# Eight weight loads move from SyncE's queue to ScalarE's, and GpSimd waits for r one product later

## The chip, the cores and the metric

The kernel runs on one core of a Trainium2 chip. The metric is the device time of one execution in microseconds; the median of three executions of the kernel before is 396.96 us (393.19 to 398.29).

## The reference, cut to what matters

Three layers follow each other on 4 x 768 tokens: a linear attention with decay, a soft mixture of experts, and a feed-forward layer.

```python
for t in range(S):                                   # attention, B=4, H=8, S=768, D=48
    cur = einsum('bhd,bhe->bhde', u[None] * kt, vt)
    y[:, :, t] = einsum('bhd,bhde->bhe', rt, state + cur)
    state = w[None, :, :, None] * state + einsum('bhd,bhe->bhde', kt, vt)
...
logits = x @ phi                                     # experts, x 3072 x 384, phi 384 x 32, E=8
d = softmax(logits, over tokens); slot_input = (d.T @ x).reshape(E, 4, 384)
slot_out[e] = relu(slot_input[e] @ w1[e]) @ w2[e]    # w1[e] 384 x 1024, w2[e] 1024 x 384
x = softmax(logits, over slots) @ slot_out
h = x @ w_in                                         # 384 x 2048, then ELU, then w_out 2048 x 384
```

All inputs and the output are float32. The weights w1 of all eight experts are 12.6 MB and are first used after the attention has ended.

## The kernel before, in words

The attention is cut into 6 chunks of 128 positions. One chunk of one batch entry is a unit, so there are 4 units in a chunk and 24 in all (`un = 4 * c + b`). The term with `u` is a number for each position and head, `bonus = sum over d of r * u * k`; it stands on the diagonal of the score matrix.

Every engine has its own program and waits on semaphores. For one unit the work goes round like this:

- SyncE (`load_chunk`) issues the loads. A load of k, r or v covers two batch entries (`g` is 0 or 1) of one chunk and is three DMAs (L376, L377, L378) of 1024, 512 and 512 pieces of 192 bytes. For each half of a chunk (c, g) it waits for `y_done` and loads v, waits for `bonus_ready`, `k_scaled` and `k_turned` and loads k of the next chunk, waits for `r_turned` and loads r of the next chunk. In chunks 1 to 4 it then issues one DMA of w1 (L402): two thirds of the rows of one expert, 1 MB in rows of 8 KB. The remaining thirds of experts 2 to 7 are six DMAs of 0.5 MB in the last chunk, those of experts 0 and 1 are loaded at the start. All of this is one queue in program order.
- GpSimd (`scale_chunk`) computes, two units ahead of TensorE, `k_nat = k * table` (L529), then in `products` `k * u` (L538) and `k * u * r` (L540), in place in `k_raw`, and then the decayed state (L567) of the current unit.
- VectorE sums `k * u * r` to `bonus` (L1028), and in its order behind that adds the state (L1100), scales the turned r into `r_pair` (L1035), copies x (L1047) and masks scores (L1041).
- ScalarE (`attend_chunk` of the block `scalar`) copies y out of PSUM (L1289), copies the turned k (L1277), and writes the diagonals of the unit two ahead (L1283, eight instructions) once `bonus_ready` has come.
- TensorE turns k, r and y (L603, L696), and multiplies: key times value (L667), scores (L643), values (L686), state (L656), and in the first two units of each chunk the logits (L703, L709).

The loads of chunk c + 1 are asked for while chunk c runs. r of a pair of units is read by TensorE (L603) and by GpSimd (L540). Behind the attention follow the slots (L725), the experts (L826, L846), and a feed-forward stage of more than a thousand matmuls that keeps TensorE busy to the end.

TensorE's four middle chunks are a hardware loop (`chunks`); the other engines' attention code is written out (`attention`), and so is SyncE's. Before the attention ScalarE's queue has issued loads too: the first k, u and v.

In `products` the order is:

```python
pool.wait_ge(r_loaded[b // 2], LOADED * (un // B + 1))
pool.wait_ge(k_scaled, un + 1)
pool.tensor_tensor(... k_raw * u_sets ...).then_inc(ru_done, 1)        # L538
pool.wait_ge(ru_done, un + 1)
pool.tensor_tensor(... k_raw * r_raw ...).then_inc(ruk_done, 1)        # L540
```

Of the kernel before, what the change touches and what calls it, by code (L numbers as in the profile page):

```python
# [29 lines left out]
def wait_for(eng, sem, value):  # L30

    if isinstance(value, int) and value <= 0:
        return
    eng.wait_ge(sem, value)


def attention_moe_ffn_kernel(nc, r, k, v, w, u, phi, w1, w2, w_in, w_out, out):
    B, H, S, D = r.shape
    DM = H * D
    SLOTS = phi.shape[1]  # L40
    E = w1.shape[0]
# [8 lines left out]
    KD = DM // P  # L50
# [9 lines left out]
    with ExitStack() as ctx:  # L60
# [6 lines left out]
        def place(name, shape, dt):  # L67
            n = 4
            for s in shape[1:]:
                n *= s  # L70
            t = nc.alloc_sbuf_tensor_at(name, shape, dt, offset=cursor[0])
            cursor[0] += (n + 31) // 32 * 32
            return t
# [53 lines left out]
        w1_sb = place("w1_sb", [P, E * KD, F1], F32)  # L127
# [96 lines left out]
        def sem(name):  # L224
            return ctx.enter_context(nc.semaphore(name))
# [3 lines left out]
        r_loaded = [sem(f"r_loaded{g}") for g in range(2)]  # L229
# [6 lines left out]
        w1_loaded = sem("w1_loaded")  # L236
# [97 lines left out]
        w1_dram = w1.rearrange("e (p c) f -> e p c f", p=P)  # L334
# [7 lines left out]
        LOADED = 3 * 16  # L342
# [6 lines left out]
        def move_G(eng, n, j):  # L349
            eng.dma_start(G_T[j * GW:(j + 1) * GW, n * BANK:(n + 1) * BANK].bitcast(F32),  # L350
                          G_parts[(n - 1) * GW:n * GW, j % 2, :].bitcast(F32)).then_inc(G_moved[n], 16)
# [5 lines left out]
        def chunks(eng, body):  # L357

            body(0, True, False)
            with eng.Fori(1, CHUNKS - 1) as c:  # L360
                body(c, False, False)
            body(CHUNKS - 1, False, True)

        def attention(body):

            for c in range(CHUNKS):
                body(c, c == 0, c == CHUNKS - 1)
# [4 lines left out]
        def load(eng, out, x, c, g, loaded):  # L372

            bs, t0 = slice(2 * g, 2 * g + 2), c * P
            even, odd = (x[rev, bs].rearrange("b t i d -> t b i d") for rev in range(2))
            eng.dma_start(out[:, 0, bs, :, 0:D], even[t0:t0 + P]).then_inc(loaded[g], 16)  # L376
            eng.dma_start(out[0:HP, 1, bs, :, 0:D], odd[t0 + HP:t0 + P]).then_inc(loaded[g], 16)  # L377
            eng.dma_start(out[HP:P, 1, bs, :, 0:D], odd[t0:t0 + HP]).then_inc(loaded[g], 16)  # L378


        w_halves = [(slice(two * HP, two * HP + HP),
                     wcol[two * HP:two * HP + HP, :].rearrange("p (e two rev) -> p two rev e", two=2, rev=2)[:, two])
# [5 lines left out]
        @block.sync  # L388
        def _(sp):
            def load_r(c, g):  # L390
                load(sp, r_raw, r_dram, c, g, r_loaded)

            def load_k(c, g):
                load(sp, k_raw, k_dram, c, g, k_loaded)

            def load_v(c, g):
                load(sp, v_sb, v_dram, c, g, v_loaded)

            def load_w1(experts, thirds):

                for e in experts:
                    sp.dma_start(w1_sb[:, e * KD + thirds.start:e * KD + thirds.stop, :], w1_dram[e][:, thirds, :]  # L402
                                 ).then_inc(w1_loaded, 16)

            def load_chunk(c, first, last):


                for g in range(2):
                    un = c * B + 2 * g
                    if un > 0 and not (last and g == 1):  # L410
                        sp.wait_ge(y_done, un)
                        load_v(c + g, 1 - g)
                    if not last:
                        sp.wait_ge(bonus_ready, un + 2)
                        sp.wait_ge(k_scaled, un + 2)
                        sp.wait_ge(k_turned, un + 2)
                        load_k(c + 1, g)
                        sp.wait_ge(r_turned, un + 2)
                        load_r(c + 1, g)
                    if not first and not last:  # L420
                        load_w1([2 * (c - 1) + g], slice(0, 2))
                    if last and g == 0:
                        load_w1(range(2, E), slice(2, KD))

            sp.wait_ge(cleared, 1)
            for half in range(2):
                sp.dma_start(wcol[half * HP:half * HP + D, :], w_cols, allow_slow_non_contiguous=True
                             ).then_inc(w_loaded, 16)
            load_r(0, 0)
            load_k(0, 1)  # L430
            load_r(0, 1)
            load_v(0, 1)
            load_w1(range(2), slice(2, KD))
            sp.wait_ge(cleared, 3)
            for half in range(2):
                for two in range(2):
                    sp.dma_start(phi_sb[half * HP:half * HP + D, 2 * two:2 * two + 2], phi_rows[half, two]
                                 ).then_inc(phi_loaded, 16)
            attention(load_chunk)

            def load_w2(e):
                sp.dma_start(w2_sb[e][:, :, :], w2_dram[e]).then_inc(w2_loaded[e], 16)


            sp.wait_ge(bonus_ready, UNITS)
            sp.wait_ge(r_turned, UNITS)
            load_w2(0)
            sp.wait_ge(kv_done, UNITS - B)
            sp.wait_ge(k_turned, UNITS)
            sp.wait_ge(A_done, UNITS)  # L450
            load_w2(1)
            sp.wait_ge(y_done, UNITS)
            load_w2(2)
            sp.wait_ge(x_used, 1)
            load_w2(3)
            sp.wait_ge(x_used, 2)
            load_w2(4)
            sp.wait_ge(h_done, 1)
            load_w2(5)
            load_w2(6)  # L460
            sp.wait_ge(h_done, 2)
            load_w2(7)
            for n, cols in enumerate((slice(0, BANK), slice(BANK, F2))):
                sp.dma_start(w_in_sb[:, :, cols], w_in_dram[:, :, cols]).then_inc(w_in_loaded[n], 16)
            sp.wait_ge(so_done, 1)
            for n in range(W_OUT_PIECES):
                part = slice(n * KF2 // W_OUT_PIECES, (n + 1) * KF2 // W_OUT_PIECES)
                sp.dma_start(w_out_raw[:, part, :], w_out_dram[:, part, :]).then_inc(w_out_loaded[n], 16)

            sp.wait_ge(G_parts_ready, 2)
            for n in range(1, F2 // BANK):
                for j in range(2 if n == 1 else GROUPS):
                    move_G(sp, n, j)

            def store_group(i, first, last):
                for b in range(B):
                    sp.wait_ge(out_ready, i * B + b + 1)
                    sp.dma_start(out_dram[b, bass.ds(i * P, P)], out_sb[:, b]).then_inc(stored[b], 16)  # L480

            chunks(sp, store_group)
            for b in range(B):
                sp.wait_ge(stored[b], 16 * CHUNKS)
# [3 lines left out]
        def _(pool):  # L488
# [44 lines left out]
            def products(un):  # L533

                b = un % B
                pool.wait_ge(r_loaded[b // 2], LOADED * (un // B + 1))
                pool.wait_ge(k_scaled, un + 1)
                pool.tensor_tensor(k_raw[:, :, b], k_raw[:, :, b], u_sets, ALU.mult).then_inc(ru_done, 1)  # L538
                pool.wait_ge(ru_done, un + 1)
                pool.tensor_tensor(k_raw[:, :, b], k_raw[:, :, b], r_raw[:, :, b, :, 0:D], ALU.mult).then_inc(ruk_done, 1)  # L540


# [730 lines left out]
        def _(act):  # L1273
# [5 lines left out]
            def diagonals(un, i, two):  # L1279
                act.wait_ge(bonus_ready, un + 1)  # L1280
                wait_for(act, y_done, un - 1)
                for h in range(two, H, 2):
                    m = act.activation(scores[:, i, h, :], ident if h < H // 2 else ident_swap, ACT.Copy,  # L1283
                                       scale=bonus[:, i, h:h + 1])
                m.then_inc(diag_done, 1)
# [26 lines left out]
            def attend_chunk(c, first, last):  # L1312
                for b in range(B):
                    un, i = c * B + b, b % 2
                    if not (last and b == B - 1):
                        y_to_sbuf(un, b)
                    if last and b == 1:
                        early_exponentials()
                    if last and b == 2:
                        exponentials_to_sbuf()  # L1320
                    if not (last and b >= 2):
                        k_to_sbuf(un + 2)
                        diagonals(un + 2, i, 0)
                        diagonals(un + 2, i, 1)

            def early_exponentials():
                act.wait_ge(top_ready, 1)
# [136 lines left out]
```

## Time and profile before

| | us |
|---|---|
| median of 3 executions | 396.96 |
| profiled execution, its own time | 397.75 |
| span of the profiled execution | 396.0 |
| TensorE matmul busy | 376.7 |
| VectorE busy | 267.1 |
| ScalarE busy | 219.8 |
| GpSimd busy | 106.1 |
| mean granted TensorE clock | 0.991 |

The span runs from the first to the last recorded instruction; the execution's own time is 1.75 us longer. The attention takes about the first 125 us, the slots and experts go on to about 160 us, and the rest is the feed-forward stage. A busy share is an average over stages: what is idle on an engine counts only where another one waits for it.

### The profile page before, as it was taken

Reading aid. Unit: us, or ns where it says so; the run is one execution under the profiler, and the core shown is the slowest. Engines: PE = TensorE matmul, PEld = TensorE weight load, DVE = VectorE, ACT = ScalarE, POOL = GpSimd, SP = SyncE. Lnnn points to the kernel's source line nnn. Section 1 sums busy time; section 2 is a strip of 40 time slices with the busy share of each in tenths; the row PEclk is TensorE's granted clock in tenths of the full one; section 3 lists DMA queues with packets and bytes.
Section 4 is the critical chain, followed back from the end, with each engine's and each line's share of the span. In section 5 each row is a group of like instructions: output and inputs, shape, how many; then the busy total and the mean of one; then the engine's idle time right before and its main releaser. Section 6 shows DMA issues by size and latency. Waiting matters only on the chain.

```text
span 396.0 us, 11438 instructions
## 1 busy us (share of the span) xinstructions
PE 376.7 (95%) x4373; PEld 335.6 (85%) x4373; DVE 267.1 (67%) x513; ACT 219.8 (55%) x498; POOL 106.1 (27%) x136
## 2 busy tenths in 40 slices
PE   5988999999968999999999999999999999999997
PEld 3877889898856454389999999999999999999996
DVE  3787778886754730499966776677766776677671
ACT  2686778787773121478664446444654465455541
POOL 5887778777750000256400000000000000000000
PEclk9899999999998999999999999999999999999999
DMA  9978899998999989940001002000200020002002
GB/s 171 227 136 164 211 230 233 240 248 208 257 354 424 413 318 398 402 109 2 0 30 52 2 0 79 0 0 0 79 0 0 0 79 0 0 0 81 1 2 79
DMA packets 87280, 51.80 MB, mean 131 GB/s; under 512 B 77776, under 2 KB 83024, under 8 KB 85200
## 3 DMA queue, kind: packets, MB, share of 16 engines
q1 hardware_dynamic: 82816, 50.26, 42.9%
q10 hardware_dynamic: 4432, 1.11, 1.4%
q8 instruction: 19, 0.31, 0.3%
q14 instruction: 13, 0.11, 0.1%
HBM read 45.86 MB, written 4.72 MB: 128 GB/s over the span
## 4 chain that ended last, share of the span: by engine, by line
PE 78%; SPq 8%; DMA 4%; POOL 3%; issue 3%; DVE 3%; ACT 0%; POOLq 0%; DVEq 0%
PE psum L976 17%; PE psum L978 17%; PE psum L977 16%; PE psum L911 6%; DMA r_raw<-in_r_dram 4%; SPq L376 3%; PE psum L846 3%; PE psum L603 3%; PE psum L826 3%; SPq L377 2%; PE psum L643 2%; PE psum L686 2%; SPq L378 2%; POOL k_raw L540 2%; PE psum L656 1%
## 5 line engine op out<-in xcount | busy, mean ns | idle before, releaser
L978 PE MATMUL psum<-w_out_hi,elu_lo 128*128 128x384 f32 x372 | 125.8, 338 | 0.0
L976 PE MATMUL psum<-w_out_hi,elu_hi 128*128 128x384 f32 x372 | 125.7, 338 | 0.0
L977 PE MATMUL psum<-w_out_lo,elu_hi 128*128 128x384 f32 x372 | 125.3, 337 | 0.0
L1403 ACT ACTIVATE exp_h<-psum 128x512 f32<-128x512 f32 x96 | 57.6, 600 | 97.6 <-PE psum L911 97.4
L1249 DVE SCALAR_TENSOR_TENSOR elu<-psum,neg_part 128x512 f32<-128x512 f32 x96 | 66.3, 690 | 57.0 <-ACT neg_part L1390 57.0
L977 PEld LDWEIGHTS psum<-w_out_lo,elu_hi 128*128 128x128 f32 x372 | 69.8, 188 | 3.9
L976 PEld LDWEIGHTS psum<-w_out_hi,elu_hi 128*128 128x128 f32 x372 | 70.4, 189 | 0.0
L978 PEld LDWEIGHTS psum<-w_out_hi,elu_lo 128*128 128x128 f32 x372 | 69.9, 188 | 0.0
L1241 DVE TENSOR_TENSOR elu_lo<-elu,elu_hi 128x512 fp32r<-128x512 f32 x96 | 67.0, 698 | 0.6
L1283 ACT ACTIVATE scores<-ident_wide,bonus 128x128 f32<-128x128 f32 x192 | 58.8, 390 | 6.0 <-DVE bonus L1028 5.8
L1390 ACT ACTIVATE neg_part<-exp_h 128x512 f32<-128x512 f32 x96 | 60.1, 627 | 1.7 <-DVE elu L1249 1.3
L1041 DVE COPY_PREDICATED scores<-mask,psum 128x512 f32<-128x512 uint32 x48 | 33.2, 736 | 18.9 <-PE psum L643 17.8
L1262 DVE CAST elu_hi<-elu 128x512 fp32r<-128x512 f32 x96 | 43.2, 450 | 0.6
L911 PE MATMUL psum<-c_T,G_T 128*128 (+1 forms) x96 | 37.5, 396 | 0.2 <-DVE G_T L1228 0.2
L686 PE MATMUL psum<-scores,v_sb 64*64 64x128 f32 (+1 forms) x768 | 26.3, 247 | 2.3 <-issue 1.9
L643 PE MATMUL psum<-r_pair,k_pair 48*64 48x128 f32 (+1 forms) x768 | 21.2, 245 | 6.6 <-DVE r_pair L1035 3.6
L584 POOL TENSOR_TENSOR w_out_lo<-w_out_raw,w_out_hi 128x384 fp32r<-128x384 f32 x16 | 17.6, 1104 | 32.4 <-ACT w_out_hi L1385 32.4
L529 POOL TENSOR_TENSOR k_nat<-k_raw,k_table 128x384 f32<-128x384 f32 x23 | 23.2, 1008 | 9.4 <-PE psum L667 7.0
L686 PEld LDWEIGHTS psum<-scores,v_sb 64*64 64x64 f32 x768 | 22.9, 135 | 3.3 <-issue 3.3
L538 POOL TENSOR_TENSOR k_raw<-k_raw,u_row 128x384 f32<-128x384 f32 x22 | 22.2, 1007 | 11.2 <-DMA r_raw<-in_r_dram 9.2
L643 PEld LDWEIGHTS psum<-r_pair,k_pair 48*64 48x64 f32 x768 | 18.7, 133 | 7.5 <-issue 7.4
L540 POOL TENSOR_TENSOR k_raw<-k_raw,r_raw 128x384 f32<-128x384 f32 x22 | 22.1, 1006 | 1.7
(156 smaller groups left out, 409.4 us busy)
## 6 DMA issues: line engine op xcount, KB each, us to landing
w<-in_moe_w_dram SPq DMA_DIRECT2D x8, 1536.0 KB, 9.7
w_sb<-in_moe_w_dram SPq DMA_DIRECT2D x8, 1024.0 KB, 5.9
out_dram<-out_sb SPq DMA_DIRECT2D x24, 192.0 KB, 1.9
w_sb<-in_moe_w_dram SPq DMA_DIRECT2D x8, 512.0 KB, 6.4
w_out_raw<-in_moe_w_out_dram SPq DMA_DIRECT2D x4, 768.0 KB, 15.9
r_raw<-in_r_dram SPq DMA_DIRECT2D x12, 192.0 KB, 3.2
r_raw<-in_r_dram SPq DMA_DIRECT2D x24, 96.0 KB, 3.6
w_in_sb<-in_moe_w_in_dram SPq DMA_DIRECT2D x1, 2304.0 KB, 17.2
```

The source lines that it names most:

```text
L643: m = pe.matmul(ps_A[two][e0:e0 + HP, a, cols], k_pair[rows, i, a, e0:e0 + HP], r_pair[rows, i, a, cols], start=True, stop=True, skip_grou ...
L686: m = pe.matmul(ps_y[e * HP:e * HP + HP, two, q * P + cols.start:q * P + P], v_sb[rows, q, b, 2 * e + two, :], scores[rows, i, h, cols], s ...
L911: pe.matmul(banks[4 + f % RING][:, :], G_T[:, f * P:(f + 1) * P], c_T[:, bass.ds(i * BANK, BANK)], start=True, stop=True).then_inc(ffn_don ...
L976: pe.matmul(acc, hi, w_out_hi[:, f, :], start=(f == 0), stop=False)
L977: pe.matmul(acc, hi, w_out_lo[:, f, :], start=False, stop=False)
L978: m = pe.matmul(acc, lo, w_out_hi[:, f, :], start=False, stop=(f == KF2 - 1))
L1241: dve.tensor_tensor(elu_lo[:, f % RING, :], elu[:, f % 2, :], elu_hi[:, f % RING, :].bitcast(F32), ALU.subtract).then_inc(lo_done, 1)
L1249: dve.scalar_tensor_tensor(out=elu[:, f % 2, :], in0=banks[4 + f % RING][:, :], scalar=0.0, in1=neg_part[:, f % 2, :], op0=ALU.max, op1=AL ...
L1262: dve.tensor_copy(elu_hi[:, f % RING, :], elu[:, f % 2, :]).then_inc(hi_done, 1)
L1283: m = act.activation(scores[:, i, h, :], ident if h < H // 2 else ident_swap, ACT.Copy, scale=bonus[:, i, h:h + 1])
L1390: act.activation(neg_part[:, f % 2, :], exp_h[:, f % 2, :], ACT.Relu, bias=1.0, scale=-1.0).then_inc(neg_ready, 1)
L1403: act.activation(exp_h[:, f % 2, :], banks[4 + f % RING][:, :], ACT.Exp).then_inc(exp_done, 1)
```

## The change

Two things are moved, and nothing is added or dropped. The eight DMAs of w1 that belong to chunks 1 to 4 are issued by ScalarE instead of SyncE, one behind the diagonals in the first and the third unit of each chunk. The eight DMAs at the start and in the last chunk stay with SyncE. And in `products` GpSimd waits for r between its two products, no longer ahead of both.

```diff
+        def load_w1(eng, experts, thirds):
+            for e in experts:
+                eng.dma_start(w1_sb[:, e * KD + thirds.start:e * KD + thirds.stop, :], w1_dram[e][:, thirds, :]
+                              ).then_inc(w1_loaded, 16)
...
-            def load_w1(experts, thirds):
-
-                for e in experts:
-                    sp.dma_start(w1_sb[:, e * KD + thirds.start:e * KD + thirds.stop, :], w1_dram[e][:, thirds, :]
-                                 ).then_inc(w1_loaded, 16)
...
                         sp.wait_ge(r_turned, un + 2)
                         load_r(c + 1, g)
-                    if not first and not last:
-                        load_w1([2 * (c - 1) + g], slice(0, 2))
                     if last and g == 0:
-                        load_w1(range(2, E), slice(2, KD))
+                        load_w1(sp, range(2, E), slice(2, KD))
...
             def products(un):
 
                 b = un % B
-                pool.wait_ge(r_loaded[b // 2], LOADED * (un // B + 1))
                 pool.wait_ge(k_scaled, un + 1)
                 pool.tensor_tensor(k_raw[:, :, b], k_raw[:, :, b], u_sets, ALU.mult).then_inc(ru_done, 1)
                 pool.wait_ge(ru_done, un + 1)
+                pool.wait_ge(r_loaded[b // 2], LOADED * (un // B + 1))
                 pool.tensor_tensor(k_raw[:, :, b], k_raw[:, :, b], r_raw[:, :, b, :, 0:D], ALU.mult).then_inc(ruk_done, 1)
...
                         diagonals(un + 2, i, 0)
                         diagonals(un + 2, i, 1)
+                    if not first and not last and b % 2 == 0:
+                        load_w1(act, [2 * (c - 1) + b // 2], slice(0, 2))
```

## Rows read from the trace of the kernel before

**Rows 1.** The page's chain that ended last: shares of the span by engine.

```profile
PE 78%; SPq 8%; DMA 4%; POOL 3%; issue 3%; DVE 3%; ACT 0%; POOLq 0%; DVEq 0%
```

**Rows 2.** Timeline of TensorE: start, length, operation, count, idle before and its releaser.

```profile
29.06 0.90 PE L643 MATMUL psum<-r_pair,k_pair 48*64 48x128 f32 x32 [0.99 <-DVE r_pair L1035]
...
36.81 0.56 PE L686 MATMUL psum<-scores,v_sb 64*64 64x128 f32 x15 [1.38 <-issue]
...
67.90 0.65 PE L667 MATMUL psum<-v_sb,k_nat 128*48 128x48 f32 x16 [0.16 <-issue]
...
85.09 0.58 PE L667 MATMUL psum<-v_sb,k_nat 128*48 128x48 f32 x16 [0.16 <-issue]
...
92.65 0.33 PE L709 MATMUL psum<-ident_wide,logits_now 128*128 128x128 f32 x1 [0.62 <-DVE state_sum L1100]
...
95.14 0.56 PE L667 MATMUL psum<-v_sb,k_nat 128*48 128x48 f32 x16 [0.22 <-DMA v_sb<-in_v_dram]
...
102.93 0.90 PE L643 MATMUL psum<-r_pair,k_pair 48*64 48x128 f32 x32 [0.94 <-DVE r_pair L1035]
...
112.87 0.90 PE L643 MATMUL psum<-r_pair,k_pair 48*64 48x128 f32 x32 [1.31 <-DVE r_pair L1035]
...
119.97 0.70 PE L643 MATMUL psum<-r_pair,k_pair 48*64 48x128 f32 x23 [2.97 <-issue]
```

**Rows 3.** Timeline of SyncE's queue, chunks 2 to 4: start and length of an issue.

```profile
71.06 2.41 SPq L376 DMA_DIRECT2D k_raw<-in_k_dram  x1
...
77.27 0.62 SPq L402 DMA_DIRECT2D w_sb<-in_moe_w_dram  x1
...
80.03 2.53 SPq L376 DMA_DIRECT2D k_raw<-in_k_dram  x1
...
89.90 3.22 SPq L376 DMA_DIRECT2D k_raw<-in_k_dram  x1
...
99.89 2.37 SPq L376 DMA_DIRECT2D k_raw<-in_k_dram  x1
...
103.06 0.64 SPq L378 DMA_DIRECT2D k_raw<-in_k_dram  x1
```

**Rows 4.** Windows: stretch, busy time of each engine, PE clock, DMA share, GB/s.

```profile
85.00:95.00 10.00, 9.21 (x249) 8.20 (x249) 7.41 (x17) 7.15 (x22) 7.24 (x9) 1.00 0.88 215
...
93.00:94.00 1.00, 1.00 (x44) 1.00 (x48) 0.86 (x3) 1.00 (x5) 0.86 (x2) 1.00 0.18 32
...
109.00:138.00 29.00, 24.41 (x378) 16.19 (x380) 17.21 (x43) 11.94 (x32) 5.80 (x6) 0.94 1.02 398
138.00:142.00 4.00, 4.00 (x40) 1.41 (x36) 3.12 (x3) 0.60 (x1) 0.00 (x0) 1.00 0.56 192
```

**Rows 5.** Timeline of GpSimd, where it waited for r.

```profile
25.64 1.00 POOL L538 TENSOR_TENSOR k_raw<-k_raw,u_row 128x384 f32<-128x384 f32 x1 [1.07 <-DMA r_raw<-in_r_dram]
...
99.42 1.01 POOL L538 TENSOR_TENSOR k_raw<-k_raw,u_row 128x384 f32<-128x384 f32 x1 [1.44 <-DMA r_raw<-in_r_dram]
100.50 1.00 POOL L540 TENSOR_TENSOR k_raw<-k_raw,r_raw 128x384 f32<-128x384 f32 x1
...
109.45 1.01 POOL L538 TENSOR_TENSOR k_raw<-k_raw,u_row 128x384 f32<-128x384 f32 x1 [2.07 <-DMA r_raw<-in_r_dram]
```

**Rows 6.** Timeline of VectorE, the sum behind the second product.

```profile
101.53 0.55 DVE L1028 TENSOR_REDUCE bonus<-k_raw 128x8 f32<-128x384 f32 x1 [1.27 <-POOL k_raw L540]
```

**Rows 7.** Timelines of ScalarE and of both issuing queues.

```profile
5.66 0.76 ACTq L378 DMA_DIRECT2D v_sb<-in_v_dram  x1
...
77.21 0.59 ACT L1289 COPY y_T<-psum 128x512 f32<-128x512 f32 x1 [0.17 <-PE psum L686]
78.26 0.59 ACT L1277 COPY k_pair<-psum 128x512 f32<-128x512 f32 x1 [0.47 <-PE psum L603]
...
5.77 1.70 SPq L378 DMA_DIRECT2D k_raw<-in_k_dram  x1
```

**Rows 8.** The moved rows of G, by line: issue durations in ns, minimum, median, maximum.

```profile
L350 ACTq DMA_DIRECT2D G_T<-G_parts x2: 621/742/864, 170.0 to 170.7; - x2
```

More of the change, by code:

```diff
@@ L432, in _ @@
             load_v(0, 1)
-            load_w1(range(2), slice(2, KD))
+            load_w1(sp, range(2), slice(2, KD))
             sp.wait_ge(cleared, 3)
```

## The prediction

> **What bounds the kernel now.** I read the chain of waits first. Of the 396.0 us, 78% are TensorE and 8% are SyncE's queue [rows 1]. TensorE is the bound nearly everywhere. A change in loading is worth only what TensorE stands idle in the attention for late data. So I went to TensorE's timeline and took every gap there.
>
> The gaps are few [rows 2]. One of 0.99 us, at 28 us, waits for `r_pair`. Between 68 and 91 us there is nothing but 0.16 us twice. Then come 0.62 us at 92, 0.22 at 95, 0.94 at 102 and 1.31 at 112, and all of these end on VectorE or on a DMA. Two more, 1.38 us at 35 and 2.97 us at 117, have the releaser "issue": TensorE waited for nothing that the profile shows. I put them aside until the end.
>
> What is behind the late gaps? The one at 102: r lands, GpSimd starts `k * u` at 99.42 after 1.44 us of idleness, then `k * u * r` at 100.50 [rows 5], then VectorE sums the bonus at 101.53 after 1.27 us of idleness [rows 6], and behind that sum, in VectorE's order, stands the `r_pair` for which TensorE waits. At 109.45 the same happens with 2.07 us of idleness on GpSimd. So r comes too late, and late by more each time.
>
> Why? In SyncE's queue a normal issue takes 0.64 us and that of w1 takes 0.62. But the first DMA of k behind each w1 takes 2.41, 2.53, 3.22 and 2.37 us [rows 3]. Something holds the queue there until the big transfer is through. The ends of these four issues are 73.47, 82.56, 93.12 and 102.26 us, so one half chunk costs SyncE 9.09, 10.56 and 9.14 us, 9.60 on average. TensorE needs (85.09 - 67.90) / 2 = 8.60 us [rows 2]. The stream of loads is thus slower than TensorE by about 1 us in each half, it falls behind from 60 us on, and it uses up its lead at about 91 us. That is the picture the gaps give.
>
> Are the DMA engines themselves full? The share over 85 to 95 us is 0.88, and in one microsecond, 93 to 94, it is 0.18 with 32 GB/s [rows 4]. That is the end of the longest held issue (93.12): the engines ran dry behind SyncE. So it is the queue that sets the stream's rate, at least in part.
>
> **The reordered wait.** GpSimd's `k * u` takes 1.0 us and starts 1.08 us ahead of the next product [rows 5]. Where GpSimd stood idle for r by 1.07 us or more, the second product now starts when r lands, and the bonus comes 1.0 to 1.08 us earlier. Where it did not wait, nothing changes. This adds no instruction and no wait. Queued behind the moved wait are only `k * u * r` and what followed it before.
>
> In chunk 0 this is a single case (25.64 us) and the gap of 0.99 us behind it goes: **1.0 us**. The bounds: 0, if the gap of 1.38 us at 35 grows by as much, and 1.0. I take 1.0, since the rows show no reason for the former.
>
> **The moved issues.** SyncE loses eight issues of 0.62 us, about 0.66 with the pause behind each (an estimate from the rows around them). I cost the rest of the half from the rows: nine issues of 0.66 are 5.9 us, and a held issue of 2.4 to 3.2 us instead of 0.66 adds 1.8 to 2.6, so 7.7 to 8.5 us if the hold stays as it is, against TensorE's 8.60. If the hold goes with w1, it is about 6 us. In both cases SyncE is no longer slower than TensorE, and it waits again for `y_done`. The stream then keeps the lead that it has at 60 us, and r lands before GpSimd is ready. The late gaps then go: 0.62 + 0.22 + 0.94 + 1.31 = **3.1 us**. The bounds are 0, if the loads stay as late as they are and the reordering gains nothing there, and 3.1. The reordering alone covers 1.08 us of it, whatever happens to the stream.
>
> The Trainium skill ("DMA: Bandwidth & Descriptors", section "Issuing engines are not separate DMA queues") says that DMAs from different engines run on the same 16 DMA engines and that a second issuer saves only the sequencer's issue time. By that rule alone the hold stays and 8 x 0.66 us of SyncE's time go, the upper of my two cases. The 0.18 share at 93 us speaks for more than that.
>
> **What ScalarE pays.** One issue in every second unit. Its nearest rows are 0.76 us at 5.66 [rows 7] and 0.62 to 0.86 us for the two in the feed-forward stage [rows 8]. It falls between the last diagonal of one unit and the copy of y in the next. There ScalarE waits 0.17 us for y and then 0.47 us for the turned k [rows 7], together 0.64 us. So an issue of 0.62 is covered, and one of 0.86 shifts the next diagonals by 0.2 us. I take 0, as the row of the same stage and the same kind of load, 0.76, leaves 0.1 us. The bounds are 0 and 8 x 0.22 = 1.8 us, and if an issue were held as k's is, much more (a rival below). Without this cover, eight issues would cost 5 to 7 us.
>
> Against a held issue on ScalarE: at 5.66 us its queue issued in 0.76 us while SyncE's was held for 1.70 us from 5.77 on [rows 7].
>
> **What carries through.** From 109 to 138 us the DMA engines are full, then 0.56 busy for 4 us while SyncE waits for the experts' first product [rows 4]. That leaves 1.8 us of reserve ahead of it, and the weights behind it are asked for by TensorE's progress, so they move with it. The loads of the last chunk also come earlier, as SyncE is no longer behind. I carry all of the gain to the end.
>
> **Sum.** 1.0 + 3.1 = 4.1 us of gaps. I keep 0.5 us for a gap that remains or moves, so 3.6 us. The profiled execution took 397.75 us, 0.79 above the median of 396.96. So 394.2 on its own scale, and **393.4 us** as a median.
>
> **Rivals.**
>
> 1. *The stream stays as slow.* The hold ends when w1 is through, whoever issued it, and the engines, not the queue, set the rate. For it: shares near 1 in other stretches. Against it: 0.88 and the dry microsecond. Then only the reordering gains: 1.0 + 1.1 = 2.1 us, 395.6 on the profile's scale, 394.9 as a median.
>
> 2. *w1 overtakes r.* In SyncE's queue w1 stood behind r. ScalarE's w1 leaves when the diagonals are done, near the end of the half, when r may be under way. The held issues show what a w1 does to others: about 2 us beyond the normal. r then lands about 2 us later, takes back what the queue gained and the 1.08 us of reordering in the late halves, and only chunk 0's 1.0 us stays: 396.0. For it: w1's issue at 77.27 stood right behind r's, and ScalarE came to its new place at 77.21, with the copy of y [rows 3, 7]. Against: SyncE will issue r up to 2 us earlier. The Trainium skill (the same page, "Queues, rings and completion order") says that a DMA engine takes turns between queues packet by packet; by that rule w1 does get in beside r rather than behind it, and no row here shows two loaded queues in the attention.
>
> 3. *Slower: ScalarE's issue is held.* The engine waits in order, and behind it stand the y copy, the k copy and eight diagonals. If each of the eight issues took 2.4 us, as k's do, then 2.4 - 0.64 = 1.76 us of each would be left, 14.1 us in all. No row says how much of it VectorE and TensorE can take up, so I take the middle between none and all, 7.0 us reaching TensorE. Less 4.1 it is 2.9 us slower than before, 399.9; with nothing taken up 10.0 us slower, 407.0. With the middle it turns to a loss from an issue of 0.64 + 2 x 4.1 / 8 = 1.7 us on. Against it stands the row at 5.66 us.
>
> 4. *Better: the unexplained gaps shrink too.* 1.38 and 2.97 us, if they depend on a full DMA queue. Half of each gives 2.2 us more, 391.2.
>
> **Chances.** Forecast 0.52, rival 1 0.17, rival 2 0.13, rival 3 0.08, rival 4 0.10. 2% is 7.9 us, about what a measurement can tell from no change. All cases but the upper half of rival 3 (0.04) and an extreme of rival 4 lie within it: faster 0.03, same 0.93, slower 0.04. For the range I take 390.0 (rival 4 with a us more) to 398.5 (rival 2, and the upper part of the 393.19 to 398.29 in which unchanged runs lie); rival 3 is left out from its middle on.
>
> **What would show it.** Right: the first issue of k in each half takes under 1.5 us; SyncE waits for `y_done` before v in chunks 3 to 5; GpSimd's second product, not its first, waits for r, and for less than 0.5 us; TensorE's gaps at 92 to 112 us are gone; the span is near 392.4. Wrong: w1 issues on ScalarE above 1 us, with diagonals behind them late; or r landing as late as before after a w1; or the gain made at 112 us given back in a longer "issue" gap at 117 us or in a wait for weights at 160 us.

## The result and the profile after

The changed kernel is slower, by less than 2%. Its median was 400.19 us (398.70 to 401.57) against 395.66 us for the kernel before beside it, a ratio of 1.0138 with an interval of 1.0077 to 1.0198. A second comparison, with 12 runs against 32, gave 398.96 against 397.80 us and 1.0055, 1.0020 to 1.0089. Both intervals share 1.008 to 1.009; by the two ratios the loss is 2 to 5.5 us. Ratios leave out the few executions that fell in a slower state of the chip, and can lie up to 0.3% beside the quotient of the two medians. I had forecast 393.4 us and a gain.

The profiled execution took 398.84 us with a span of 397.1, only 1.1 above the one before: it is among the quickest of the changed kernel, set beside one of the kernel before that took longer than its median. So I read from it where time is lost, not how much. Line numbers of TensorE, VectorE and ScalarE are two lower than before, and L538 is now GpSimd's second product.

First the page's shares of the chain, which answer [rows 1]:

```profile
PE 75%; SPq 10%; DMA 6%; DVE 3%; issue 2%; POOL 2%; ACT 0%; POOLq 0%; DVEq 0%
```

TensorE lost 3 points of it, SyncE's queue and the DMAs gained 4. Then TensorE's timeline of the changed kernel, which answers [rows 2]:

```profile
35.35 0.56 PE L684 MATMUL psum<-scores,v_sb 64*64 64x128 f32 x15 [1.10 <-issue]
...
49.36 0.56 PE L665 MATMUL psum<-v_sb,k_nat 128*48 128x48 f32 x16 [0.27 <-issue]
57.45 0.33 PE L707 MATMUL psum<-ident_wide,logits_now 128*128 128x128 f32 x1 [1.06 <-DVE state_sum L1098]
...
95.03 0.33 PE L707 MATMUL psum<-ident_wide,logits_now 128*128 128x128 f32 x1 [1.08 <-DVE state_sum L1098]
...
112.70 0.66 PE L601 MATMUL psum<-ident_wide,r_raw 128*128 128x128 f32 x4 [1.08 <-DMA r_raw<-in_r_dram]
...
121.12 1.22 PE L641 MATMUL psum<-r_pair,k_pair 48*64 48x128 f32 x23 [1.87 <-issue]
```

The gap of 0.99 us at 28 us is gone and the row that stood at 36.81 stands at 35.35, 1.5 us earlier. From 57 us on the late gaps have not gone but come earlier, and there are more of them: ten of 0.2 us or more with a releaser, 5.7 us in all, where four with 3.1 us were read before. The last row stands at 121.12 where it stood at 119.97. Between 50 and 121 us TensorE thus lost 2.6 us against the kernel before.

Next, what SyncE's queue did [rows 3] and when ScalarE's queue issued w1:

```profile
72.99 0.56 SPq L376 DMA_DIRECT2D k_raw<-in_k_dram  x1
...
75.59 0.66 SPq L377 DMA_DIRECT2D r_raw<-in_r_dram  x1
76.29 1.72 SPq L378 DMA_DIRECT2D r_raw<-in_r_dram  x1
78.06 2.04 SPq L376 DMA_DIRECT2D v_sb<-in_v_dram  x1
80.14 2.13 SPq L377 DMA_DIRECT2D v_sb<-in_v_dram  x1
...
83.06 0.56 SPq L376 DMA_DIRECT2D k_raw<-in_k_dram  x1
...
87.28 3.29 SPq L376 DMA_DIRECT2D v_sb<-in_v_dram  x1
...
92.11 0.56 SPq L376 DMA_DIRECT2D k_raw<-in_k_dram  x1
...
97.86 3.62 SPq L377 DMA_DIRECT2D v_sb<-in_v_dram  x1
...
102.27 0.56 SPq L376 DMA_DIRECT2D k_raw<-in_k_dram  x1
```

```profile
74.95 0.40 ACT L1281 ACTIVATE scores<-ident_wide,bonus 128x128 f32<-128x128 f32 x1
75.13 0.33 ACTq L383 DMA_DIRECT2D w_sb<-in_moe_w_dram  x1
75.26 2.14 ACT L1281 ACTIVATE scores<-ident_wide,bonus 128x128 f32<-128x128 f32 x7
```

The hold has not gone with w1. It has moved from k to v and grown: 2.0 and 2.1 us in one half, 3.3 and 3.6 in others. The first issue of k in each half is now 0.56 us, as I had said, and nothing is won by it: from the end of one to that of the next it is 10.07, 9.05 and 10.16 us, 9.76 on average, where [rows 3] gave 9.60. In the last of these SyncE stood waiting for TensorE for 1.4 us; the others hold no such wait. Such a wait shows as a pause ahead of an issue and not in its length, and L377 and L378, which wait for nothing, are held as well: so the hold is no wait for another engine, although the waits view of the kernel before puts 4.6 us of SyncE's time down to VectorE's bonus. And ScalarE issued w1 at 75.13, next to the first of the eight diagonals behind which it stands in the program. The second and third DMA of r went out at 75.59 and 76.29. So w1 came in front of part of r.

Last, GpSimd where it waited longest for r, and the page's landing times of r, in us:

```profile
55.39 1.00 POOL L538 TENSOR_TENSOR k_raw<-k_raw,r_raw 128x384 f32<-128x384 f32 x1 [3.19 <-DMA r_raw<-in_r_dram]
```

```profile
r_raw<-in_r_dram SPq DMA_DIRECT2D x12, 192.0 KB, 5.3
r_raw<-in_r_dram SPq DMA_DIRECT2D x24, 96.0 KB, 5.8
```

The second product waits, as intended, but for up to 3.19 us, behind `k * u`. r takes 5.3 and 5.8 us to land where the page before had 3.2 and 3.6. k is late too: GpSimd waited for it three times, 6.5 us in all, where it was 2.4 us before.

### The profile page after: what moved, and what is told of

Read it like the earlier page. It is cut to its first block, busy times and chain, and to the rows that moved or that the text cites. A ratio compares the mean times of both kernels' runs of the same rounds, so it can differ in the third digit from the quotient of the medians.

```text
span 397.1 us, 11438 instructions
## 1 busy us (share of the span) xinstructions
PE 378.1 (95%) x4373; PEld 336.0 (85%) x4373; DVE 266.3 (67%) x513; ACT 219.7 (55%) x498; POOL 105.7 (27%) x136
## 4 chain that ended last, share of the span: by engine, by line
PE 75%; SPq 10%; DMA 6%; DVE 3%; issue 2%; POOL 2%; ACT 0%; POOLq 0%; DVEq 0%
PE psum L974 17%; PE psum L976 16%; PE psum L975 16%; PE psum L909 5%; DMA r_raw<-in_r_dram 5%; SPq L377 5%; SPq L376 3%; PE psum L844 3%; PE psum L824 3%; SPq L378 2%; PE psum L641 2%; PE psum L601 2%; PE psum L684 2%; DMA k_raw<-in_k_dram 2%; POOL k_raw L538 1%
## 5 line engine op out<-in xcount | busy, mean ns | idle before, releaser
L641 PE MATMUL psum<-r_pair,k_pair 48*64 48x128 f32 (+1 forms) x768 | 22.2, 250 | 3.8 <-issue 1.9
L538 POOL TENSOR_TENSOR k_raw<-k_raw,r_raw 128x384 f32<-128x384 f32 x22 | 22.2, 1008 | 11.4 <-DMA r_raw<-in_r_dram 10.1
L641 PEld LDWEIGHTS psum<-r_pair,k_pair 48*64 48x64 f32 x768 | 19.5, 136 | 5.0 <-issue 4.7
```

The source lines that it names most:

```text
L641: m = pe.matmul(ps_A[two][e0:e0 + HP, a, cols], k_pair[rows, i, a, e0:e0 + HP], r_pair[rows, i, a, cols], start=True, stop=True, skip_grou ...
```

## The experiments

All ratios are to the kernel before, run on the same chip beside them.

**The halves of the change.** First w1's move alone: the changed kernel with this undone.

```diff
+                pool.wait_ge(r_loaded[b // 2], LOADED * (un // B + 1))
                 pool.wait_ge(k_scaled, un + 1)
                 pool.tensor_tensor(... u_sets ...)
                 pool.wait_ge(ru_done, un + 1)
-                pool.wait_ge(r_loaded[b // 2], LOADED * (un // B + 1))
```

> The eight w1 loads on ScalarE's queue as in the changed kernel, GpSimd's wait for r ahead of both products as before. Theory A (w1 on its own queue gets in beside the r load of the same half, which lands about 2 us later): the whole loss sits here, ratio to before 1.015 to 1.025, as the reordering no longer softens it; r lands at 5 to 6 us after its issue where before it was 3.2. Rival B (the later wait in GpSimd is what hurts, by some order that I don't see): ratio 0.99 to 1.00.

Measured: 404.45 us, 1.0199 (1.0161 to 1.0236). The whole loss is here. The timeline of GpSimd in it, at its longest wait for r:

```profile
76.55 1.00 POOL L536 TENSOR_TENSOR k_raw<-k_raw,u_row 128x384 f32<-128x384 f32 x1 [3.99 <-DMA r_raw<-in_r_dram]
```

Its r landed in a median of 3.7 and 4.5 us, less late than I had expected (5 to 6), and its waits in GpSimd for r still came to 20.3 us. The time from issue to landing is thus not the whole of the lateness: where SyncE is behind, r is also asked for late.

Then the wait alone: the kernel before with the inverse of that edit.

> GpSimd waits for r between its two products, all w1 loads on SyncE's queue as before. Theory A: 1 to 2.5 us faster than before, ratio 0.993 to 0.998; the gap of 0.99 us at 28 us is gone and those at 92 to 112 us are shorter by up to 1.08 us. Rival B: as slow as the changed kernel, ratio 1.01 to 1.02. Rival C (the gain in the attention is lost later, in weights that land no earlier): ratio 1.00 with the attention's end 1 to 2 us earlier.

Measured: 396.14 us, 0.9954 (0.9923 to 0.9984). It gains about 2 us, as theory A said. The gap at 28 us is gone, and one of the late gaps is cut from 0.94 to 0.21:

```profile
103.00 0.90 PE L643 MATMUL psum<-r_pair,k_pair 48*64 48x128 f32 x32 [0.21 <-DVE r_pair L1035]
...
110.58 0.66 PE L603 MATMUL psum<-ident_wide,r_raw 128*128 128x128 f32 x4 [1.22 <-DMA r_raw<-in_r_dram]
```

But a new gap of 1.22 us stands in front of the turning of r itself. The moved wait can't help there, as TensorE needs r without GpSimd. Another of 1.11 us, at 85 us, waits for v. All gaps with a releaser from 57 to 121 us are 3.1 us in this trace, as before; what is shorter in their neighbourhood is the "issue" gap at 117 us, 1.05 us where it was 2.97.

**The changed kernel again**, unedited.

> The changed kernel once more, with more runs of both beside it. The first interval was 1.0077 to 1.0198; the two halves alone gave 1.0199 (w1 moved) and 0.9954 (wait moved), whose product is 1.015. Theory A (the halves add up, and the first dominates): ratio 1.008 to 1.018. If they interact, as when the moved wait gives back most of what late r costs: ratio below 1.007.

Measured: 1.0055 (1.0020 to 1.0089), below the product of the halves, 1.015, which the first comparison's 1.0077 to 1.0198 holds. r landed in 5.3 and 5.6 us, as in the first trace. By this run the moved wait gives back more when r is late than when it is not, up to one product, 1.08 us, in each half; by the first one the halves simply add up. That stays open; both times the change is a loss.

**w1 ahead of r in one queue.** The kernel before with w1 and r exchanged:

```diff
                         load_k(c + 1, g)
+                        if not first:
+                            load_w1([2 * (c - 1) + g], slice(0, 2))
                         sp.wait_ge(r_turned, un + 2)
                         load_r(c + 1, g)
-                    if not first and not last:
-                        load_w1([2 * (c - 1) + g], slice(0, 2))
```

> Only SyncE's queue is used, as before, but each w1 load is issued between k and r of its half and no longer behind r. GpSimd as before. Theory A (what counts is that w1's megabyte comes ahead of r): r lands later by about 2.5 us and the time rises by as much as in w1 on ScalarE's queue or more, ratio 1.01 to 1.03. Rival D (it needs two queues): ratio 0.995 to 1.005.

Measured: 400.18 us, 1.0080 (1.0042 to 1.0117). One queue, and a loss all the same. The page's landing times in it, then a gap of TensorE:

```profile
r_raw<-in_r_dram SPq DMA_DIRECT2D x12, 192.0 KB, 5.5
r_raw<-in_r_dram SPq DMA_DIRECT2D x24, 96.0 KB, 5.4
```

```profile
86.14 0.65 PE L603 MATMUL psum<-ident_wide,r_raw 128*128 128x128 f32 x4 [1.08 <-DMA r_raw<-in_r_dram]
```

r is as late as in the changed kernel. That the megabyte is ahead of r is enough for a loss, though not for the 1.01 that theory A asked for at least. And it is less than the 1.0199 of w1 on ScalarE's queue, with GpSimd's wait in its old place in both, so order is not all. Nor does r's landing time tell the loss: 5.5 us here against 3.7 there.

**w1 on ScalarE's queue, later.** From the changed kernel:

```diff
                         y_to_sbuf(un, b)
+                    if not first and not last and b % 2 == 1:
+                        load_w1(act, [2 * (c - 1) + b // 2], slice(0, 2))
...
-                    if not first and not last and b % 2 == 0:
-                        load_w1(act, [2 * (c - 1) + b // 2], slice(0, 2))
```

> As the changed kernel, but ScalarE issues each w1 load one unit later: behind the copy of y in the second and the fourth unit of a chunk, so at the start of the next half, when r has been asked for and mostly moved, and v is asked for next. Theory A (only the moment relative to r matters): r lands again in about 3.5 us, SyncE's long issue is that of v or k, and the time is 2 to 4 us below before, ratio 0.990 to 0.997. Rival D (two loaded queues cost the DMA engines throughput whatever the moment): ratio 1.005 to 1.02, like the changed kernel.

Measured: 406.49 us, 1.0238 (1.0206 to 1.0270), the slowest of all. My theory A had said 0.990 to 0.997, but it wasn't tested cleanly: in chunk 2 ScalarE issued w1 at 70.05 us and SyncE the first DMA of r only at 70.66, so w1 was again ahead of r. Two rows of its TensorE and one of SyncE's queue:

```profile
47.49 0.38 PE L665 MATMUL psum<-v_sb,k_nat 128*48 128x48 f32 x6 [3.25 <-issue]
...
118.13 0.66 PE L601 MATMUL psum<-ident_wide,r_raw 128*128 128x128 f32 x4 [2.58 <-DMA r_raw<-in_r_dram]
```

```profile
65.67 4.26 SPq L377 DMA_DIRECT2D k_raw<-in_k_dram  x1
```

r lands in 3.4 and 3.9 us, but now k is held, by 4.26 us in one issue, and r is asked for late behind it. And the "issue" gap at 47 us is 3.25 us, where it was 0.24 before.

**The same, with w1 kept behind r by a signal.**

```diff
                         load_r(c + 1, g)
+                        if not first:
+                            sp.nop().then_inc(r_asked, 1)
...
                     if not first and not last and b % 2 == 1:
+                        act.wait_ge(r_asked, 2 * (c - 1) + b // 2 + 1)
                         load_w1(act, [2 * (c - 1) + b // 2], slice(0, 2))
```

> As w1 on ScalarE one unit later, with one addition: SyncE signals that it has issued r of the half, and ScalarE waits for that signal before its w1 load. So w1 can never start ahead of r, but v and k of the next half are issued beside it from the other queue. Theory A1 (what hurts is w1 ahead of r): the loss goes, ratio 0.990 to 1.000. Theory A2 (a megabyte holds back whatever small load is beside it, and from a second queue it also gets ahead of v and k): r lands in time but k late, ratio 1.005 to 1.02.

Measured: 401.79 us, 1.0106 (1.0059 to 1.0152). Half of the loss of the version without signal goes. SyncE runs behind TensorE at times while ScalarE follows TensorE, and without the signal w1 then slips in front of r; with it this can't be. What is left lies in the range of theory A2, and outside that of A1: w1 ahead of r was not all that hurt.

**And with v held back until w1 is issued.** From the former:

```diff
                             sp.nop().then_inc(r_asked, 1)
+                            sp.wait_ge(w1_asked, 2 * (c - 1) + g + 1)
...
                         load_w1(act, [2 * (c - 1) + b // 2], slice(0, 2))
+                        act.nop().then_inc(w1_asked, 1)
```

> As w1 on ScalarE behind r, and in addition SyncE waits for ScalarE's signal that w1 has been issued before it issues v of the next half. All loads are asked for in the same order as in the kernel with only GpSimd's wait moved, only w1's come from the other queue. Theory A2 (the order of the loads decides, not the queue): ratio 0.99 to 1.005, near the 0.995 of that kernel; the signal costs up to 0.5 us of a half. Rival D (two loaded queues cost throughput or hold SyncE longer, whatever the order): ratio 1.01 to 1.03.

Measured: 402.75 us, 1.0149 (1.0103 to 1.0194). The order of the loads is that of the kernel with the wait alone, at 0.9954, and it did not bring the time back: theory A2's range ended at 1.005. Its ScalarE once stood waiting for the signal, and the gap in TensorE near 48 us is there:

```profile
92.76 0.59 ACT L1280 COPY k_pair<-psum 128x512 f32<-128x512 f32 x1 [1.55 <-SPq L423]
```

```profile
49.09 0.38 PE L670 MATMUL psum<-v_sb,k_nat 128*48 128x48 f32 x6 [2.70 <-issue]
```

**Its order and moment on SyncE's queue.** From the kernel with the wait alone:

```diff
                         sp.wait_ge(y_done, un)
+                        if 2 * (c - 1) + g > 0:
+                            load_w1([2 * (c - 1) + g - 1], slice(0, 2))
                         load_v(c + g, 1 - g)
...
-                    if not first and not last:
-                        load_w1([2 * (c - 1) + g], slice(0, 2))
```

> GpSimd's wait moved and all loads on SyncE's queue, but each w1 load waits for the start of the next half and is issued there ahead of v, no longer right behind r. Order and moment are those of the kernel in which ScalarE issues w1 in order (ratio 1.0149 [1.0103, 1.0194]); only the queue is another, and ScalarE waits for nothing. Theory A2 (order and moment of the megabyte decide): ratio 1.005 to 1.02, as there, with k late and TensorE's long issue gap near 48 us, where that kernel had 2.70 us against 0.24 before. Rival D (the second queue itself, or ScalarE's waits for the signal, cost what that kernel lost): ratio 0.993 to 1.002, near the wait alone.

Measured: 398.56 us, 1.0043 (1.0007 to 1.0079), between the two theories. The 0.9 points above the wait alone are the moment's; the two intervals don't meet, though they come from two chips. Most of them may be one gap, again of 2.70 us, 2.46 us more than before and 0.6% of the time:

```profile
47.87 0.38 PE L667 MATMUL psum<-v_sb,k_nat 128*48 128x48 f32 x6 [2.70 <-issue]
```

The other 1.1 points of the former version belong to the second queue or to its signals; the two were not separated.

**No w1 pieces in chunks 1 to 4.** From the kernel with the wait alone:

```diff
-                    if not first and not last:
-                        load_w1([2 * (c - 1) + g], slice(0, 2))
...
-            pe.wait_ge(w1_loaded, 16 * 2 * E)
+            pe.wait_ge(w1_loaded, 16 * E)
...
-                                      w1_sb[:, e * KD + c, n * BANK:(n + 1) * BANK],
+                                      w1_sb[:, e * KD + KD - 1, n * BANK:(n + 1) * BANK],
```

> GpSimd's wait moved, and the eight w1 loads of chunks 1 to 4 left out; the experts' first product reads the third that is loaded for all three thirds, with the same instructions. It shows what the attention takes without that traffic. Theory A2: no issue of SyncE in chunks 1 to 4 above 1.5 us, no wait for r or k in the attention, 3 to 5 us below before, ratio 0.987 to 0.993. If late loads are no matter of w1 at all (small pieces of 192 bytes are too slow by themselves): ratio 0.995, as with the wait alone.

Measured: 391.61 us, 0.9870 (0.9831 to 0.9908). This is the time if the eight pieces cost nothing. It computes another result, as two thirds of w1's rows are never loaded. GpSimd's waits in it over the attention, in total, times, and the longest:

```profile
POOL slot_T L570 <- PE psum L684: 11.5, 1, 11.5
POOL k_nat L527 <- PE psum L665: 11.2, 15, 2.0
```

No wait for a DMA is left, and no issue of SyncE from 38 us until the next large loads at 110 us took over 1.4 us. Every late k and r is thus the work of the eight pieces. The windows view of the same 40 us, first before and then here, tells more:

```profile
60.00:100.00 40.00, 38.83 (x1058) 35.30 (x1058) 32.10 (x64) 31.93 (x91) 30.28 (x35) 1.00 0.96 236
60.00:100.00 40.00, 39.68 (x1096) 36.11 (x1097) 32.22 (x66) 33.10 (x97) 33.86 (x39) 1.00 0.78 145
```

The small loads alone keep the DMA engines 0.78 busy, and with w1 it is 0.96. As an estimate from rows: 0.78 of TensorE's 8.60 us a half are 6.7 us, and 1.05 MB at the 398 GB/s of [rows 4] are 2.6 us. Together that is 9.3 us of DMA work in a half for which TensorE needs 8.60, whoever issues it.

**Half the bytes beside r.** From the changed kernel:

```diff
-                    if not first and not last and b % 2 == 0:
-                        load_w1(act, [2 * (c - 1) + b // 2], slice(0, 2))
+                    if not first and not last:
+                        load_w1(act, [2 * (c - 1) + b // 2], slice(b % 2, b % 2 + 1))
```

and the wait for `w1_loaded` counts the eight DMAs more.

> As the changed kernel, but ScalarE issues 0.5 MB of w1 in every unit of chunks 1 to 4 where it had issued 1 MB in every second one: the same bytes, half of them beside r. Theory A (r is late by what of w1 moves beside it): the loss halves, ratio 1.000 to 1.008. Rival D (any w1 traffic from a second queue, wherever it falls, costs the same): ratio 1.010 to 1.018.

Measured: 398.68 us, 1.0013 (0.9981 to 1.0045), and r landed in 4.7 and 4.6 us, between the two kernels. As the first theory said. Its interval overlaps that of the changed kernel on the same chip (1.0020 to 1.0089), so the size of the gain is not settled; the range of rival D is out.

**Cut in two on SyncE's queue**, one half behind r and one between v and k, with GpSimd's wait moved:

```diff
                         load_v(c + g, 1 - g)
+                        if not first and not last:
+                            load_w1([2 * (c - 1) + g], slice(1, 2))
...
-                        load_w1([2 * (c - 1) + g], slice(0, 2))
+                        load_w1([2 * (c - 1) + g], slice(0, 1))
```

Here too the wait for `w1_loaded` counts eight DMAs more.

> GpSimd's wait moved, all loads on SyncE's queue, and each w1 load of 1 MB cut into two of 0.5 MB, one behind r as before and one between v and k. Theory A2 (SyncE is held because the three issues behind a megabyte, 2 us, are shorter than its transfer of 3.5 us): each half fits under the issues behind it, no issue above 1.5 us is left, SyncE's half chunk takes 7.5 to 8.6 us and the time is 2 to 4 us below before, ratio 0.990 to 0.995. Against it: the bytes ahead of k and r are the same over a half, and the piece ahead of k and r brings them 1.5 us later: ratio 0.997 to 1.005.

Measured: 396.68 us, 0.9984 (0.9949 to 1.0019): nothing won. Its GpSimd waited for k, 11.8 us in all, where it was 7.4 us with the wait alone:

```profile
POOL k_nat L531 <- DMA k_raw<-in_k_dram: 11.8, 7, 2.5
```

Holds of 1.3 to 2.1 us stood at r, w1 and v in place of one longer hold, against theory A2, which had none above 1.5. Smaller pieces of the same bytes don't help.

**Fewer pieces in the attention.** With GpSimd's wait moved, one piece of chunk 4, and then both, are issued in the last chunk:

```diff
-                    if not first and not last:
+                    if not first and not last and not (c == CHUNKS - 2 and g == 0):
                         load_w1([2 * (c - 1) + g], slice(0, 2))
                     if last and g == 0:
+                        load_w1([E - 2], slice(0, 2))
                         load_w1(range(2, E), slice(2, KD))
```

> GpSimd's wait moved, all loads on SyncE's queue, and one of the eight w1 pieces, that of the first half of chunk 4, issued in the last chunk ahead of the six remaining thirds. Theory A2 (each piece costs SyncE a held issue of about 2 us, felt once the lead is used up at 90 us): the last waits for k and r in the attention go, 1 to 2 us less than with the wait alone, ratio 0.990 to 0.995. Against it: the DMA engines are full from 109 to 138 us with 1.8 us in reserve, and 1 MB takes 2.5 us there, ratio 0.995 to 1.000.

> As with one piece later, with both pieces of chunk 4 issued in the last chunk. Theory A2 with room behind: 2 to 3 us less than with the wait alone, ratio 0.988 to 0.994. If the reserve behind the attention binds: 5 us more of DMA work there against 1.8 us of reserve, ratio 0.997 to 1.005, with TensorE waiting for w1 at 134 us or for w2 and w_in from 148 us on.

Measured: one piece 394.81 us, 0.9934 (0.9906 to 0.9962); two 395.31 us, 0.9946 (0.9911 to 0.9981). One piece later is the fastest version that computes all, though its interval overlaps that of the wait alone. The second piece brings nothing more, and lies between its two expectations.

## Why the prediction was wrong, point by point

**The step that failed** is the one on the moved issues: "In both cases SyncE is no longer slower than TensorE", from 7.7 to 8.5 us a half if the hold stays and about 6 us if it goes. The upper case did not even fit my own rows: a half had taken SyncE 9.60 us, and 9.60 less the 0.66 of w1 is 8.94, still above TensorE's 8.60. The sum had left out v, whose last issue was held in the kernel before as well, for 1.88 us at 87.91. Both cases also assumed that the hold could not grow. It did, and fell on v: 3.3 and 3.6 us. A half still took SyncE 9.76 us. I had read [rows 3] rightly, that a small load behind w1 is held, but only rival 1, at 0.17, had the DMA engines set the rate. The run with no pieces speaks for that: without the megabyte there is no hold, with it there is one, in whichever order and from either queue, and by the estimate there a half asks 9.3 us of them. By that estimate no choice of queue brings it under 8.60.

**The place of w1** was wrong too. I put ScalarE's issue at the end of the eight diagonals, 77.2 us in the old trace, where SyncE had it. It came beside the first, 2 us earlier, and so beside r. I wrote as rival 2 that w1 would overtake r, with 0.13, and priced it at 396.0. The mechanism is the one that happened; measured were 399 to 400 us. Its price assumed that the moved wait only loses its gain; the run of w1 alone shows that the move costs 2% before that wait softens it. I had also written that r came "late by more each time"; GpSimd's waits for r before were 1.70, 0.79, 1.76, 1.44 and 2.07 us from 71 us on, so the first were no shorter, and TensorE then had slack for them.

**The reordered wait** was right in its number: 2.1 us as the gain in rival 1, and 1.8 us (0.9954) measured, interval 0.6 to 3.1. The gap at 28 us went, as named. The other term, 1.08 us in the late gaps, is not shown: in its trace they add up to 3.1 us as before, and an "issue" gap is 1.9 us shorter. So that the sum agrees is in part luck.

**ScalarE's cost** was right: its issues took 0.33 to 0.39 us, less than the 0.62 to 0.86 of the rows that I had gone by, and were never held. Rival 3 is out. So is the fear for the 117 us gap: it was 1.87 us in one trace and 2.42 in the other, against 2.97.

**The rule of the Trainium skill** ("DMA: Bandwidth & Descriptors", "Issuing engines are not separate DMA queues"), that a second issuer saves only issue time, fits: nothing was saved beyond it. The same page on taking turns between queues ("Queues, rings and completion order") fits rival 2, since r was overtaken; the turns themselves are in no row here. I weighed the 0.18 share of one microsecond [rows 4] against the first and gave it too much. It was one dry microsecond in ten, and over 60 to 100 us the share was 0.96.

**The forecast of r in time** failed with it: r's landing rose from 3.2 to 5.3 us, and my own list of what would show me wrong ("r landing as late as before after a w1") was met by more than its terms.

**The "issue" gaps**, which I had put aside, can be read further. The DMA view also lists a queue "instruction", in transfers of 16 KB. In the fifteen traces all 51 "issue" gaps of TensorE of 0.5 us or more from 30 to 200 us end 1.2 to 1.6 us after such a transfer has ended; this holds for those at 35 and 117 us of the kernel before. In the kernel with w1 on ScalarE's queue one unit later, the view over 41.50 to 45.12 us has the whole megabyte and no instruction transfer, and the next 0.94 us has one. TensorE went on at 47.49:

```profile
q10 hardware_dynamic: 143, 1.05, 72.5%
q1 hardware_dynamic: 816, 0.16, 23.2%
```

```profile
q1 hardware_dynamic: 1218, 0.23, 120.2%
q8 instruction: 1, 0.02, 6.1%
```

In the other two kernels with a gap of 2.70 us there, the transfer also starts within 0.2 us of the last packet of the megabyte, and 7.3 and 7.6 us after the one before it, where the kernel before has 4.8. So these gaps look like TensorE waiting for its instructions, the longer when w1 is moving as the next ones are due. That is read from the traces; no run moved the instructions alone.

Still open: why two queues in the same order cost 1.1 points more than one (the signals or the queue).

## What to carry to other kernels

In this kernel a big load in the middle of a stream of small ones delayed the small ones behind it, whoever issued it. Before moving a load to a second queue, add up the DMA work of a period and compare it with what the bounding engine needs: where it is more, no queue helps, only fewer bytes in that stretch. Then ask which load it will be ahead of, and whether that one has slack. One queue keeps that order by itself; on a second queue the load follows its own engine's progress, and that engine may issue it ahead of the work in front of it. A cheap gain is to put a wait just before the instruction that needs it.

## What I had not expected of the hardware

ScalarE's queue issued a DMA that stands behind eight activations as soon as the first had started: 75.13 against a first start of 74.95, with 2.3 us of activations still to come. Its issue took 0.33 to 0.39 us there, SyncE's of the same size 0.62 when issues follow each other and 0.35 behind a wait. And no form of the megabytes in the attention was free: with all eight the best version stood at 0.9954, with seven at 0.9934, with none at 0.9870. And a gap of TensorE grew from 0.24 to 3.25 us where, by the trace, a transfer of instructions started right behind one of them.
